# Turning h, p and the logits on VectorE, and p times h on 32 by 32 tiles, in a retention and mixture-of-experts kernel

## What was changed

h is turned on VectorE in blocks of 32 by 32: `turn_h` makes `hB` from each tile of `hT`, whose columns are padded from 432 to 448. The slot sum of the logits is one product, which leaves them slot-major, four times over the partitions. The pads are masked in that form, with a comparison of each column's position and the chunk's token count on GpSimd (`pad_positions`, `mask_logits`). p is turned in blocks on VectorE (`slot_weights`), and so are the logits for their store (`logit_rows`); the store's row indices are laid out by quadrant to match. p times h runs as 14 blocks of four matmuls, each with a 32 by 32 stationary block and 256 moving columns, on all sixteen 32 by 32 tiles of TensorE. In the routing, the tile product (which gives the token of each row) is issued ahead of `w2_parts`, and most of `w2_parts` of the first group moves between the first chunk's h tiles. The waits of `x_turn` and `h_keep`, and the places of some steps in each engine's order, follow.

```diff
             def x_turn(i, s):
                 pe.wait_ge(s_xg[s], 16 * (i + 1))
-                if isinstance(i, int) and i > 0:
-                    pe.wait_ge((s_hra, s_hrv)[s % 2], 4 * (i - 1) + s // 2 + 1)
+                if not isinstance(i, int) or i > 1:
+                    pe.wait_ge(s_aka, i - 1)
+                    pe.wait_ge(s_akv, i - 1)
...
             def logits(i):
...
-                for s in range(NS):
-                    mm = pe.matmul(bank[7][0:SUB, s * P:(s + 1) * P], lraw[:, s * SUB:(s + 1) * SUB], slotsum, start=True, stop=True)
-                mm.then_inc(s_c2, 1)
-
-            def rows_turn(i, half, s):
-                pe.wait_ge(s_hT, FT * i + 4 * half + 4)
...
+                pe.matmul(bank[7][:, 0:TC], slotsum, lraw, start=True, stop=True).then_inc(s_c2, 1)
+
+            def p_times_h(i):
+                pe.wait_ge(s_pB, i + 1)
+                pe.wait_ge(s_hB, FT * (i + 1))
                 alone(i)
-                for n_ in range(4):
-                    mm = pe.transpose(bank[TURN_BANK[s]][0:SUB, n_ * P:(n_ + 1) * P], hT[:, 4 * half + n_, s * SUB:(s + 1) * SUB], ident)
-                mm.then_inc(s_ht, 1)
-
-            def logits_turn(i):
...
-            def p_turn(i):
...
-            def p_times_h(i):
...
+                for j in range(NBK):
+                    for n_ in range(4):
+                        i_, c_ = (n_ + j) % 4, j % 4
+                        r_ = slice(BK * i_, BK * (i_ + 1))
+                        mm = pe.matmul(ybank[BK * c_:BK * (c_ + 1), i_, 0:FT * BK], pB[r_, j, :], hB[r_, :, j, :], start=(j < 4), stop=(j + 4 >= NBK))
+                mm.then_inc(s_c5, 1)
...
                 for half in range(2):
-                    for s in range(NS):
-                        mm = pe.matmul(bank[2 + half][s * SLOTS:(s + 1) * SLOTS, :], pT[0:SUB, s, :], hrow[0:SUB, s, half * 512:(half + 1) * 512],
-                                       start=True, stop=True)
-                mm.then_inc(s_c5, 1)
...
# VectorE
-            def rows_keep(i, half, s):
-                dve.wait_ge(s_ht, 2 * NS * i + NS * half + s + 1)
-                dve.tensor_copy(hrow[0:SUB, s, half * 512:(half + 1) * 512], bank[TURN_BANK[s]][0:SUB, :]).then_inc(s_hrv, 1)
+            def turn_h(i, m):
+                dve.wait_ge(s_hT, FT * i + m + 1)
+                dve.transpose(hB[:, m, :, :].rearrange("p j f -> p (j f)"), hT[:, m, :]).then_inc(s_hB, 1)
...
+            def mask_logits(i):
                 dve.wait_ge(s_c2, i + 1)
+                dve.wait_ge(s_pr, i + 1)
+                dve.tensor_tensor(lm[:, 0:TC], bank[7][:, 0:TC], lm[:, 0:TC], ALU.add).then_inc(s_lm, 1)
+
+            def logit_rows(i):
+
                 if not isinstance(i, int) or i > 0:
                     dve.wait_ge(s_ltst, 16 * NS * i)
...
+                for q_ in range(4):
+                    p_ = slice(BK * q_, BK * (q_ + 1))
+                    windows = lm[p_, WIN * q_:WIN * q_ + TC].rearrange("p (s r) -> p s r", r=SUB)[:, :, 0:BK]
+                    last = dve.transpose(lrows[p_, :, :], windows)
+                last.then_inc(s_lc, 1)
...
             def slot_weights(i):
-                dve.wait_ge(s_c4, i + 1)
-                dve.tensor_copy(pT[0:SUB, :, :], bank[7][0:SUB, 0:NS * SLOTS].rearrange("p (n s) -> p n s", s=SLOTS)).then_inc(s_pT, 1)
+                dve.wait_ge(s_p, i + 1)
+                dve.transpose(pB[:, :, :].rearrange("p j s -> p (j s)"), pe_[:, :]).then_inc(s_pB, 1)
...
# GpSimd
+            def pad_positions(i):
+
+                if not isinstance(i, int) or i > 0:
+                    pool.wait_ge(s_p, i)
+                of_chunk = cnt[:, i:i + 1] if isinstance(i, int) else cnt_x[:, 0:1]
+                pool.sem_inc(s_alone_pool, 1)
+                pool.tensor_scalar(lm[:, 0:TC], pos[:, :, :].rearrange("p s r -> p (s r)"), of_chunk, -BIG, ALU.is_ge, ALU.mult).then_inc(s_pr, 1)
...
# ScalarE
             def h_keep(i, m):
                 act.wait_ge(s_H, FT * i + m + 1)
-                act.activation(hT[:, m, :], bank[OUT[m % 2]][:, 0:TC], ACT.Relu).then_inc(s_hT, 1)
+                if not isinstance(i, int) or i > 0:
+                    act.wait_ge(s_hB, FT * (i - 1) + m + 1)
+                act.activation(hT[:, m, 0:TC], bank[OUT[m % 2]][:, 0:TC], ACT.Relu).then_inc(s_hT, 1)
...
# TensorE, routing
-            w2_parts(0, 0, range(KT))
             pe.wait_ge(s_rpool, 1)
             pe.wait_ge(s_ract, 1)
             for j in range(T):
...
             mm.then_inc(s_rp, 1)
-            w2_parts(0, 1, range(2))
+            w2_parts(0, 0, range(2))
...
# TensorE, the order of the expert stage
             for s in range(NS):
                 if s == 2:
-                    w2_parts(0, 1, range(2, KT))
-                    pe.wait_ge(s_r, routed("load"))
+                    w2_parts(0, 0, range(2, 3))
+                    pe.wait_ge(s_r, routed("cnt"))
                 x_turn(0, s)
 
             for i in range(MAIN):
                 c = i > 0
                 h_tile(i, 0)
                 if c:
-                    rows_turn(i - 1, 1, 2)
-                    rows_turn(i - 1, 1, 3)
                     logits(i - 1)
                 else:
+                    w2_parts(0, 0, range(3, KT))
+                h_tile(i, 1)
+                if not c:
+                    w2_parts(0, 1, range(KT))
+                h_tile(i, 2)
+                if c:
+                    p_times_h(i - 1)
+                else:
                     w2_turn(0, 0)
+                h_tile(i, 3)
+                if not c:
                     w2_turn(0, 1)
-                h_tile(i, 1)
-                if c:
-                    logits_turn(i - 1)
-                h_tile(i, 2)
-                h_tile(i, 3)
-                if c:
-                    p_turn(i - 1)
                 h_tile(i, 4)
                 if c:
-                    p_times_h(i - 1)
+                    product_turn(i - 1)
                 h_tile(i, 5)
-                if c:
-                    product_turn(i - 1)
-                for s in range(NS):
-                    rows_turn(i, 0, s)
                 h_tile(i, 6)
...
                 h_tile(i, 7)
                 if c:
                     times_w2(i - 1)
-                    logit_parts(i)
-                    rows_turn(i, 1, 0)
-                    rows_turn(i, 1, 1)
                 else:
...
+                logit_parts(i)
```

More of the change, by code:

```diff
@@ L45 @@
 TC = SUB * NS
+BK = 32
+NBK = -(-TC // BK)
+TP = NBK * BK
+WIN = SUB // 4
 MAIN = NE
@@ L73 @@
 C_DUMP = C_RST + NE * T
-C_N = C_DUMP + NCH * NS
+C_HOLE = C_DUMP + NCH * NS
+C_N = C_HOLE + NS
 N_16 = 3 * P + T
@@ L80 @@
 ROUTE = ["hsum", "t4", "rk", "k", "qi", "qf", "far", "r", "t",
-         "T", "rows0", "rows1", "rows2", "idp", "idx", "lrow0", "pad0", "load",
+         "T", "rows0", "rows1", "rows2", "idp", "idx", "lrow0", "pad0", "load", "cnt",
          "pad", "dump", "lrow", "more", "nmore", "n"]
-EXTRA = ["more", "each", "upto", "first", "before", "e_sum", "hot", "own", "own_first", "q", "near", "t", "T", "Tp", "Tj", "rows",
+EXTRA = ["more", "each", "upto", "first", "before", "e_sum", "e_hot", "total", "e_total", "own_total", "cnt", "hot", "own", "own_first", "q", "near", "t", "T", "Tp", "Tj", "rows",
          "idp", "idx", "lrow0", "pad0", "pad", "dump", "lrow", "e_of"]
@@ L122, in shape_constants @@
     c[:, C_DUMP:C_DUMP + NCH * NS] = (np.arange(NCH * NS) % NS * (T + 1))[None, :]
+    hole = p % BK - WIN + (BK - WIN) * (p // BK)
+    in_hole = p % BK >= WIN
+    for n in range(NS):
+        c[:, C_HOLE + n] = np.where(in_hole, (NS + n * 4 * (BK - WIN) + hole) * (T + 1), 0)
     c[:, C_GS:C_GS + HEADS] = gamma[by_half][None, :] ** -p[:, None].astype(float)
@@ L152, in put @@
             (cursor if at is None else at)[0] = off + (n + 31) // 32 * 32
-            assert off + n <= base0 + 53000 * 4, (name, off + n)
+            assert off + n <= base0 + 53200 * 4, (name, off + n)
             return t
@@ L172, in program @@
         load = put("expert_load", [NE])
+        cnt = put("tokens_of_chunk", [NCH])
+        cnt_x = put("tokens_of_extra", [1])
+        lrow_q = put("logit_row_of_quadrant_row", [TW + XW], I32)
+        pos = put("position", [NS, SUB])
         ex_of = put("expert_of_extra", [NCH - MAIN], I32)
@@ L194, in program @@
         ahT = put("p_times_h_turned", [FT, SLOTS], at=b)
[L195 to L198, removed]
+        pe_ = put("lraw_p_slots", [TP], at=b)
+        lraw = pe_[:, 0:TC]
+        lm = put("logits_masked", [TC + 3 * WIN], at=b)
+        lrows = put("logit_rows", [NS, SLOTS], at=b)
+        pB = put("p_blocks_turned", [NBK, SLOTS], at=b)
         b_end = b[0]
@@ L312, in program @@
         sTm = put("slotT_masked", [KT, NE, SLOTS], at=e)
+        rs = put("ssum_inv", [1], at=e)
+        slotx = put("sum_over_ssum", [SLOTS], at=e)
+        cmx = put("cmx", [T], at=e)
+        csum = put("csum", [T], at=e)
+        csum1 = put("csum1", [T], at=e)
+        crec = put("crec", [T], at=e)
```

(96 more changed lines are left out.)

115 lines of the change are left out of this document (53 added, 62 removed).

## What the kernel has to compute

```python
def reference(q, k, v, moe_w_gate, moe_w_output_gate, moe_w1, moe_w2, moe2_phi, moe2_w1, moe2_w2):
    # retention: batch 4, 8 heads, 768 tokens, head width 64
    state = gamma * state + outer(k[t], v[t]);  y[t] = q[t] @ state / 8
    x = rows(y)                                     # 3072 x 512
    # top-1 experts: 8 experts, 512 -> 1024 -> 512
    e = argmax(x @ w_gate, axis=1)
    x[e == n] = gate * sigmoid(x @ w_output_gate)[n] * (relu(x[e == n] @ w1[n]) @ w2[n])
    # soft experts: 32 slots, 4 for each of 8 experts
    logits = x @ phi                                # 3072 x 32
    d = softmax over tokens of logits;  slot_input = d.T @ x
    slot_out = relu(slot_input @ moe2_w1) @ moe2_w2
    return softmax over slots of logits @ slot_out  # 3072 x 512
```

## The kernel as it stood

| | before |
|---|---|
| time, median of 3 | 483.56 us (483.22 to 486.21) |
| the profiled execution: time, span | 487.95 us, 486.1 us |
| PE busy | 426.6 us (88%) |
| PEld busy | 327.8 us (67%) |
| DVE busy | 220.3 us (45%) |
| ACT busy | 166.3 us (34%) |
| POOL busy | 119.2 us (25%) |
| DMA | 131.50 MB, mean 271 GB/s |
| chain that ended last | PE 74%, DMA 11%, issue 7%, DVE 3%, POOL 3%, ACT 1% |

### Its profile

The page is one execution under the profiler, slowest core; times in us unless marked ns, Lnnn a source line. Parts: engine busy times, 40 slices in busy tenths (PEclk is TensorE's granted clock), DMA queues, the critical chain, the costliest instruction groups (busy, mean ns, idle before and its releaser), DMA issues.

```text
span 486.1 us, 12961 instructions
## 1 busy us (share of the span) xinstructions
PE 426.6 (88%) x5623; PEld 327.8 (67%) x5623; DVE 220.3 (45%) x464; ACT 166.3 (34%) x329; POOL 119.2 (25%) x120
## 2 busy tenths in 40 slices
PE   1769999994759999999999999999999997799981
PEld 1668889881229658878878798778887983224551
DVE  1335888878232233434453543444544424243242
ACT  1011434346113244344344443534444422001041
POOL 3322444411051033034132340342310402010000
PEclk9987999997779999999999999999999999579995
DMA  8954999999857855668387585783823548889978
GB/s 312 413 222 158 302 386 375 394 415 435 336 177 276 342 188 187 222 200 284 129 280 263 156 299 185 232 286 110 291 84 134 211 157 331 312 354 421 419 254 287
DMA packets 30568, 131.50 MB, mean 271 GB/s; under 512 B 4224, under 2 KB 11136, under 8 KB 22080
## 3 DMA queue, kind: packets, MB, share of 16 engines
q1 hardware_dynamic: 23760, 118.29, 65.6%
q0 software_dynamic: 4176, 7.93, 5.4%
q10 hardware_dynamic: 2592, 4.72, 2.5%
HBM read 117.63 MB, written 13.29 MB: 269 GB/s over the span
## 4 chain that ended last, share of the span: by engine, by line
PE 74%; DMA 11%; issue 7%; DVE 3%; POOL 3%; ACT 1%; SPq 0%; POOLq 0%; DVEq 0%; ACTq 0%
PE sbank L1396 11%; PE sbank L1398 10%; PE sbank L1397 10%; DMA units<-in_w2t 6%; PE ybank L1458 6%; PE xbank L1501 3%; PE ybank L1483 3%; PE sbank L1619 3%; PE xbank L1362 3%; PE xbank L1327 3%; PE ybank L1586 3%; PE ybank L1411 3%; DMA qkv<-in_qkv 2%; PE xbank L1438 2%; POOL k_decayed L595 2%
## 5 line engine op out<-in xcount | busy, mean ns | idle before, releaser
L1396 PE MATMUL sbank<-xT_hi,w_hi 128*128 128x432 f32 x256 | 96.4, 377 | 1.3 <-DVE xT_lo L1036 1.3
L1398 PE MATMUL sbank<-xT_hi,w_lo 128*128 128x432 f32 x256 | 91.6, 358 | 0.0
L1397 PE MATMUL sbank<-xT_lo,w_hi 128*128 128x432 f32 x256 | 91.3, 357 | 0.0
L732 ACT ACTIVATE hT<-sbank 128x432 f32<-128x432 f32 x64 | 34.0, 531 | 109.0 <-PE sbank L1398 109.0
L872 DVE TENSOR_TENSOR w_lo<-w_raw,w_hi 128x1024 fp32r<-128x1024 f32 x32 | 39.4, 1235 | 65.2 <-ACT w_hi L675 65.2
L622 POOL DMA_INDIRECT slot_logits<-lcur,logit_row_of_row x32 | 42.2, 1318 | 102.2 <-DVE lcur L1058 94.9
L615 POOL DMA_INDIRECT xg<-x_rows,token_of_row x32 | 34.4, 1074 | 114.5 <-PE ybank L1411 94.2
L1396 PEld LDWEIGHTS sbank<-xT_hi,w_hi 128*128 128x128 f32 x256 | 48.1, 188 | 10.0 <-issue 6.6
L1398 PEld LDWEIGHTS sbank<-xT_hi,w_lo 128*128 128x128 f32 x256 | 48.0, 188 | 2.2
L1397 PEld LDWEIGHTS sbank<-xT_lo,w_hi 128*128 128x128 f32 x256 | 48.2, 188 | 1.7
L681 ACT ACTIVATE xraw<-xbank 128x512 f32<-128x512 f32 x24 | 14.3, 597 | 73.7 <-PE xbank L1327 73.7
(11 more groups left out here) (162 smaller groups left out, 589.8 us busy)
## 6 DMA issues: line engine op xcount, KB each, us to landing
units<-in_v SPq DMA_DIRECT2D x24, 1024.0 KB, 7.9
qkv<-in_qkv SPq DMA_DIRECT2D x23, 1024.0 KB, 7.7
units<-in_w2t SPq DMA_DIRECT2D x8, 2048.0 KB, 14.4
w_raw<-in_w SPq DMA_DIRECT2D x32, 512.0 KB, 4.4
w<-in_w SPq DMA_DIRECT2D x8, 2048.0 KB, 10.7
out<-orow SPq DMA_DIRECT2D x12, 512.0 KB, 5.0
x_rows<-xraw ACTq DMA_DIRECT2D x18, 256.0 KB, 7.8
units<-in_v SPq DMA_DIRECT2D x8, 512.0 KB, 4.5
```

The costliest lines, as they stand in the source:

```text
L732: act.activation(hT[:, m, :], bank[OUT[m % 2]][:, 0:TC], ACT.Relu).then_inc(s_hT, 1)
L1396: pe.matmul(out, wh, xh, start=first_, stop=False)
L1397: pe.matmul(out, wh, xl, start=False, stop=False)
L1398: return pe.matmul(out, wl, xh, start=False, stop=last_)
```

## A guess before measuring

The prediction took TensorE to set the pace of the expert stage. Savings of 26 us from eight experts, 4 us before the stage and 3 us behind it summed to 33 us, giving 451 us, range 440 to 467 us.

## Measured

Run time went down by 4.8%.

The changed kernel takes 461.59 us (median of 4 runs, 460.16 to 463.53), against 483.98 us (4 runs of the kernel before): a ratio of 0.9518, with a 95% interval of 0.9484 to 0.9552, about 23 us. The forecast was 451 us, with a range of 440 to 467 us.

What follows compares the result with a forecast made beforehand.

Steps and rivals of the forecast that it cites:

- TensorE sets the expert stage, and what leaves it shortens the stage: Expert stage: TensorE is busy in nearly every slice, so work taken off it makes each expert about 3.6 us shorter.
- a new wait: Expert stage: TensorE will wait for the next expert's x_low steps, taking 0.3 us off each expert's gain.
- p times h on 32 by 32 tiles takes 2.6 us: Expert stage: 112 records at 23 ns each take 2.6 us, 0.7 us more than the product in column groups.
- VectorE has room for the turnings: Expert stage: turnings replacing four evictions add 4 us to VectorE in a period of some 28 us, and fit.
- The stated way to a slower kernel: Expert stage: tiles run only four at a time and VectorE turnings cost several evictions: about 505 us; chance of slower 0.08.
- Eight chunks give 26 us: Expert stage: eight experts, each shorter by about 3.6 us less 0.3 us, give 26 us.
- The tile product ahead of w2 phi gives 4 us: Before the expert stage: moving the tile product ahead starts the gathers some 8 us earlier, counted as 4 us.
- The serial tail gives 3 us: Behind the last expert: the serial chain loses some 3 us.
- the sum of 33 us: Whole kernel: 26 us from eight experts, 4 us before the stage and 3 us behind the last expert.

## Looking back

### Why the prediction was right about the direction, and where its sum missed

The main cause of the faster kernel is that TensorE, which sets the pace of the expert stage, no longer turns h. A chunk's period fell from 31.95 to 28.46 us, and with 32 turnings per chunk put back on TensorE, whose results nothing reads, it rose to 31.98 us and the kernel from 461.59 to 483.12 us.

Point by point:

- **TensorE sets the expert stage, and what leaves it shortens the stage.** Right. The forecast was 3.6 us a chunk, less 0.3 us for a new wait. The trace shows 3.49 us in a steady period and 3.35 us on average over seven chunks. In steady chunks the new wait did not come: TensorE waits 1.3 us in all for x's low part, as before.
- **p times h on 32 by 32 tiles takes 2.6 us, by the rate of the small tiles of the attention stage, 23 ns a record.** Right, and for the right reason: it took 2.64 us, 23.6 ns for each of 112 records, and with each instruction cut in two the working time doubled to 5.13 us for the same columns. The Trainium skill, TensorEngine Tiling (Array Packing), Available Configurations, has sixteen tiles in this form, and under Instruction Overhead it gives each matmul some 60 cycles of overhead. At 2.4 GHz those are 25 ns, an estimate from that page; the trace's 23.6 ns is near it if each of the two records that a matmul leaves here is counted as one.
- **VectorE has room for the turnings.** Right: 634 ns each, and idle time in front of them. The stated way to a slower kernel (tiles working four at a time, turnings at several times an eviction) did not come: the product took 2.64 us, and an eviction had taken 688 ns.
- **Eight chunks give 26 us.** This step failed. Seven do, 23.5 us. The first chunk lost its turnings too, but the stretch from the count of tokens to its logit parts is 68.3 us after and 68.1 us before. The runs show why it cannot pay. TensorE waits in it for the last of eight 2 MB loads of turned w2, 1.82 us in the changed kernel. With 16 turnings added to the first chunk again, ahead of that wait, the wait was gone and the stretch was 68.0 us.
- **The tile product ahead of w2 phi gives 4 us.** The term itself was sized right: with TensorE's old order put back the kernel takes 0.0115 more of the time before, 5.6 us, and among kernels that also have the 2 MB loads in their old order it is worth 0.0075, 3.6 us, each uncertain by 2 to 3 us. What the sum left out is that the rest of the change costs about as much in the same stretch. With both orders as before, the stretch from the count of tokens to the first logit parts takes 74.6 us against 68.1 us, since the last load of turned w2 takes 15.2 us instead of 10.3 us and the products behind the wait run in 6.19 us, at a granted clock of 0.58, instead of 3.62 at 1.00. Why that load is slower is not shown. The reason given for the term was incomplete too. Counted from the count of tokens, the gathers go out 8.2 us sooner but the first h tile starts only 3.3 us sooner, as they share the DMA engines with two 2 MB loads. With one of those loads held back until they landed, they took at most 7.3 us instead of 11.8 and the h tiles began 5.9 us sooner. In the trace all of that was lost again to a wait of 4.71 us for the last load and to a granted clock of 0.56 behind it; the timed kernel, 457.4 us, was some 4 us faster, which the trace does not tie to this edit. The Trainium skill, DMA: Bandwidth & Descriptors, Issuing engines are not separate DMA queues, has transfers issued by any engine run on the same 16 DMA engines and interleave; by that rule the gathers and loads slow each other, and the trace agrees (11.8 us for the first chunk's gathers with two loads beside them, against at most 7.3 us with one of the two held back).
- **The serial tail gives 3 us** (from the last chunk's logit parts to the slots' first product). Near: 2.6 us, from 24.0 to 21.4. Of it 2.4 us lie between the last chunk's logit parts and p times h, where the turnings of h, the logits and p left the chain. How far the number is to be trusted is another matter. In six traces whose tail has the changed kernel's instructions, or these and 16 turnings, it took 18.6 to 22.3 us. From p times h to the slots' first product it was 16.1 us at a mean granted clock of 0.50, 15.2 at 0.54, 13.9 and 14.0 at 0.75, and 12.4 at 0.86; the kernel before had 15.3 us at 0.50. That the traces of before and after had nearly the same clock there is luck.

So the sum of 33 us was too large by the first chunk's 3.3 us and by the 4 us of the tile product's term, which the rest of the change paid for in the same stretch. What is left is 23.5 + 2.6 us in the trace. The medians differ by 22.4 us; the profiled execution of before, 487.95 us, was 4.0 us above its median, and which stretch held that is not known.

Not settled: whether issuing the last load of turned w2 earlier would let the gain ahead of the first logit parts through. It was not run. Nor were the row-number transfers taken away alone, nor is it known what sets the granted clock of the tail, nor why holding one load back gave a timed gain.

### What to carry to other kernels

Count the periods that pay: a saving per iteration on the busiest engine is worth its size only in iterations that this engine ends, and the first and the last often end on a transfer or a serial chain. Follow an earlier issue to where its data is used, past everything else in the queues. Before an added or removed instruction is called free because a stretch kept its length, look at the granted clock of both stretches. Spread over all sixteen tiles, these small matmuls were priced by the instruction, not by the column, at 128 and 256 columns: take the rate per record from rows of the same kernel, and give each instruction more columns rather than fewer.

### What the runs showed of the hardware

- 32 by 32 matmuls with 256 moving columns in fp32 pass at 23.6 ns a record, with 128 columns at 23 ns; 64 by 64 ones with 64 columns passed at 23 ns.
- With 224 of them in a row, TensorE stood still in the middle for nothing the profile shows, once in each chunk, 2.0 us on average; with 112 it did not. The granted clock of the stage then fell from 1.00 to 0.96.
- After a wait of 4.71 us for a load, in an otherwise busy stretch, 26 records took 6.45 us instead of 3.62. The granted clock over them was 0.56, a mean of its two levels (1.00, which is 2.4 GHz, and 0.50, 1.2 GHz), and it was 1.00 in the stretch of full work ahead of the wait; after a wait of 1.82 us they took 3.62 us at 1.00. Work that TensorE is spared ahead of a wait can be paid for twice.
- In the serial tail, where TensorE is busy 65 to 74% of the time, the same products and copies took 16.1 us at a mean granted clock of 0.50, 15.2 at 0.54, 14.0 at 0.75 and 12.4 at 0.86, in traces whose edits lay elsewhere.
- A VectorE turning of 448 fp32 columns by 32 by 32 blocks takes 634 ns; one of 32 partitions by 128 columns takes 300 ns.
